# Closing the block of engine programs without draining the Pool engine's DMA queues

**Profiler page.** The page is one execution under the profiler, slowest core; times in us unless marked ns, Lnnn a source line. Parts: engine busy times, 40 slices in busy tenths (PEclk is TensorE's granted clock), DMA queues, the critical chain, the costliest instruction groups (busy, mean ns, idle before and its releaser), DMA issues.

```text
span 1036.7 us, 18125 instructions
## 1 busy us (share of the span) xinstructions
PE 976.9 (94%) x6148; PEld 843.2 (81%) x6149; DVE 309.1 (30%) x749; ACT 354.7 (34%) x728; POOL 302.2 (29%) x318
## 2 busy tenths in 40 slices
PE   4799999999999999999999999993999999999993
PEld 3688888889888888888888989872888888888872
DVE  4421323223232322332333212542532422222221
ACT  4655433343343343343344223330322322222220
POOL 4667122322322222232332232221222222222211
PEclk9899999999999999999999999986999999999997
DMA  7821021421431312242150011320511111111111
GB/s 265 315 79 61 18 76 54 55 77 50 60 73 43 67 45 77 56 53 77 54 55 16 32 42 61 106 38 21 204 44 52 33 41 41 41 41 41 41 42 31
DMA packets 31257, 69.35 MB, mean 67 GB/s; under 512 B 5343, under 2 KB 9439, under 8 KB 31168
## 3 DMA queue, kind: packets, MB, share of 16 engines
q1 hardware_dynamic: 22064, 48.29, 18.0%
q0 software_dynamic: 5904, 13.57, 4.2%
q10 hardware_dynamic: 3200, 6.34, 2.0%
HBM read 55.43 MB, written 13.02 MB: 66 GB/s over the span
## 4 chain that ended last, share of the span: by engine, by line
PE 88%; DMA 6%; issue 1%; DVE 1%; ACT 1%; POOL 1%; SPq 0%; POOLq 0%; ACTq 0%; DVEq 0%
PE bank L1257 26%; PE bank L1243 25%; PE bank L1454 13%; PE bank L1323 13%; DMA token_lists<-token,slot 3%; PE bank L1228 2%; PE bank L1204 2%; DMA q_in<-q_t 2%; PE bank L1465 2%; PE bank L1288 2%; PE bank L1214 1%; PE bank L1312 1%; PE bank L1271 1%; DVE row_sum L884 0%; ACT q_bd L633 0%
## 5 line engine op out<-in xcount | busy, mean ns | idle before, releaser
L558 POOL TENSOR_TENSOR g_lo<-g_raw,g_hi 128x384 fp32r<-128x384 f32 x128 | 131.3, 1026 | 414.6 <-ACT g_hi L767 403.0
L730 ACT ACTIVATE sig<-bank 128x384 f32<-128x384 f32 x128 | 62.8, 491 | 351.2 <-PE bank L1243 351.1
L900 DVE SCALAR_TENSOR_TENSOR g_raw<-sig,bank 128x384 f32<-128x384 f32 x128 | 70.9, 554 | 365.3 <-ACT sig L730 360.1
L1243 PE MATMUL bank<-x_hi,w_hi 128*128 128x384 f32 x512 | 177.4, 346 | 0.1
L1243 PE MATMUL bank<-x_lo,w_hi 128*128 128x384 f32 x512 | 171.7, 335 | 1.5 <-issue 1.5
L1243 PE MATMUL bank<-x_hi,w_lo 128*128 128x384 f32 x512 | 172.8, 338 | 0.0
L1257 PE MATMUL bank<-w_hi,g_hi 128*128 128x512 f32 x384 | 156.7, 408 | 2.1 <-POOL g_lo L558 2.1
L1257 PE MATMUL bank<-w_hi,g_lo 128*128 128x512 f32 x384 | 151.2, 394 | 0.0
L1257 PE MATMUL bank<-w_lo,g_hi 128*128 128x512 f32 x384 | 150.9, 393 | 0.0
L1243 PEld LDWEIGHTS bank<-x_hi,w_hi 128*128 128x128 f32 x512 | 96.3, 188 | 5.6 <-POOL x_lo L482 0.4
L1243 PEld LDWEIGHTS bank<-x_lo,w_hi 128*128 128x128 f32 x512 | 96.4, 188 | 3.2
(11 more groups left out here) (165 smaller groups left out, 1254.4 us busy)
## 6 DMA issues: line engine op xcount, KB each, us to landing
k_in<-k_ctx SPq DMA_DIRECT2D x32, 384.0 KB, 4.4
v_in<-v_ctx SPq DMA_DIRECT2D x32, 384.0 KB, 3.2
w_raw<-w SPq DMA_DIRECT2D x8, 1024.0 KB, 5.3
token_rows<-y_sb ACTq DMA_DIRECT2D x8, 774.0 KB
q_in<-q_t SPq DMA_DIRECT2D x32, 192.0 KB, 3.2
w_raw<-w_in SPq DMA_DIRECT2D x4, 1024.0 KB, 6.9
w_raw<-w_out SPq DMA_DIRECT2D x4, 1024.0 KB, 8.5
list_id<-token_lists POOLq DMA_DIRECT2D x28, 0.5 KB, 2.3
```

The lines of the kernel that those rows point to most:

```text
L558: eng.tensor_tensor(g_lo[:, f % 2, :], g_raw[:, f % 2, :], g_hi[:, f % 2, :].bitcast(F32), ALU.subtract).then_inc(g_split, 1)
L730: eng.activation(sig[:, f % 2, :], h_bank[f % 2][:, 0:BLOCK], ACT.Tanh, scale=0.5)\
L900: eng.scalar_tensor_tensor(out=g, in0=s, scalar=1.0, in1=h_bank[f % 2][:, 0:BLOCK], op0=ALU.add, op1=ALU.mult).then_inc(g_done, 1)
L1243: mm = eng.matmul(h_bank[f % 2][:, 0:BLOCK], a, b, start=(k == 0 and n == 0), stop=(k == KC - 1 and n == 2))
```

**Starting point.**

| | us |
|---|---|
| median of three runs | 1037.0 |
| lowest and highest run | 1035.72, 1037.22 |
| the profiled execution | 1038.32 |
| its span, from the first to the last instruction | 1036.7 |
| PE busy in it | 976.9 |
| POOL busy in it | 302.2 |

**Reference program.**

```python
# attention: 4 x 8 heads, 768 positions, 64 wide; chunks of 32 with 16 left, 8 right, 8 memory keys
scores = scale * np.matmul(q_c, k_full.transpose(0, 1, 3, 2))
a = np.exp(scores - np.max(scores, axis=-1, keepdims=True))
out[:, :, c_start:c_end] = np.matmul(a / (np.sum(a, axis=-1, keepdims=True) + 1e-09), v_full)
# dense layer: x is 3072 x 512, w_in 512 x 2048, w_out 2048 x 512
h = x @ w_in
x = (h * (1.0 / (1.0 + np.exp(-h)))) @ w_out
# experts: 8 of 512 x 1024 and 1024 x 512
e_idx = np.argmax(x @ w_gate + modality_bias[modality_id], axis=1)
for e in range(E):
    mask = e_idx == e
    out[mask] = gate_w[mask, None] * (np.maximum(x[mask] @ w1[e], 0.0) @ w2[e])
```

**Patch.**

```diff
-        block = ctx.enter_context(nc.Block())
+        block = ctx.enter_context(nc.Block(no_gpsimd_drain=True))
```

**Effect.** Run time went down by 0.83%.

| | before | after |
|---|---|---|
| median, us | 1037.11 (1035.72 to 1037.56, 4 runs) | 1028.37 (1027.79 to 1029.28, 4 runs) |
| the profiled execution, us | 1038.32 | 1028.19 |
| its span, us | 1036.7 | 1026.5 |
| time outside its span, us | 1.62 | 1.69 |

The ratio is 0.9917, with a 95% interval of 0.9904 to 0.9929: the changed kernel is 8.7 us faster by the medians (7.4 to 10.0 us by the interval), where 8.7 us were forecast.

A forecast was written before the change was run, and what follows sets the result against it. PE was taken to bound the body, with POOL's closing drain then fully exposed. Removing it (-8.72 us, barrier form 0, time outside the span unchanged) took the median from 1037.0 to 1028.3 us, range 1026.3 to 1030.8.

The forecast's parts named there:

- Where the time is: Closing barrier: POOL's drain, 8722 ns, lies fully exposed behind the body, so its removal counts in full, minus 8.72 us.
- The landing: End of body: last scatter, issued at 1023.56, lands 4.0 us later at 1027.56, and sets the end once the drain goes.
- The form of the barrier: Closing barrier without POOL's drain: a replacement or changed message exchange costs minus 0.2 to plus 0.3 us, taken as 0.
- What the drain does: POOL's closing drain: looks up each of 106 issued DMAs, landed or not, at 80.5 ns each, above a 188 ns base.
- Done elsewhere, outside the span: Behind the program: the runtime's own drain takes 8.72 us, outside part 10.3 us, time 1037.0; chance 0.11 with next-execution rival.
- Done by the opening drain of the next execution: Kernel start: kept entries lengthen the opening drain from 188 ns to 8.7 us, time 1037.0; chance 0.11 with outside-the-span rival.
- the slower case: Kernel start: delayed opening puts the half-clock stretch on dense products, costing 5.1 us more, time 1042.1; chance 0.04.
- Smaller gain by look-ups at the issue: Body: POOL's issues take over look-ups, 106 times 80.5 ns, nearly all hidden; partial return, 1028.3 to 1030.5 us, inside forecast's range.
- The range: Measured time: 1026.3 to 1030.8 us, for unknown costs and run spread below, partial return and run spread above.

The follow-up runs named there:

- the kernel that keeps its closing drain: Kernel before, closing drain kept, plus a POOL drain at every fourth tile: 1023.76 us against 1033.43, and again 1024.17 against 1033.66.
- the ladder: Separate small program, not the kernel: twelve blocks with different POOL DMA counts, each with its own barrier; drains took 46 ns plus 81.6 ns per DMA.
- the ladder's L82: Block of that small program with no DMA of its own and none owed, but a fill beside its drain: 611 ns.
- the ladder's block of 160: Block of that small program with 160 small POOL DMAs: POOL stood still 9.07 us after 113 issues; the drain took 3876 ns.
- The drain by hand: Kernel after, with one drain written as POOL's last instruction: 1033.11 us against 1033.60 of the kernel before, ratio 0.9997; the drain took 8722 ns.
- the ladder's L77: Block of that small program with no DMA, behind a block of 32 DMAs without the POOL drain: its drain took 3217 ns.
- The run with 64 more: 64 more small POOL DMAs in the last attention block: 1031.31 us added to the kernel before, 1024.06 to the kernel after; unchanged kernel before 1033.60.
- the early drain: Kernel before, closing drain kept, plus one POOL drain ahead of the tile loop's last turns: 1029.47 us, ratio 0.9965; early drain 8.87 us, closing 396 ns.

**Why the prediction was right.**

**Where the time is.** The step that mattered was to read the rows of L87, as the timeline and the chain show nothing behind 1024.56. The drain was fully exposed, and it was worth its full length: 8.72 us by the row, 8.74 by the medians, 8.72 brought back by hand. The interval of the measurement is 7.4 to 10.0 us, so that the last digits agree is luck; that the row comes back to the nanosecond, and the time with it, is not.

**The landing.** The prediction put it at 1027.56 from the longest landing time, on the assumption that the last scatter was the longest to land; the branch at 1027.6 spoke for it, and the wait's own row gives the same. In the kernel after it took 3.2 us. That is the spread between executions: in two later profiles of the kernel after it was 3.4 and 3.7, and in the two of the kernel that keeps its closing drain 3.2.

**The form of the barrier.** Bounded by -0.2 and +0.3 us, taken as 0. From POOL's branch to the release it is 0.3 us in the kernel after (1026.2 to 1026.5). Before, it was 0.2 from the branch to the drain's start and 0.2 from the drain's end to the release. The bounds held. That the other engines' messages would get in the way was priced at nothing, with 0.9 us of room (1027.6 minus 1026.7). In the profiled execution that room was used up: DVE comes to the barrier at 1026.2, together with POOL, so a barrier message of DVE at 1026.3 is already as late as POOL. That cost nothing here, but in this execution a faster landing would have won nothing: DVE, whose last instruction of work ends at 1021.65, takes 4.5 us to get there, in loop and branch instructions and the gaps between them (the longest is 2.6 us). In the two later profiles of the same kernel, DVE came 0.4 and 0.7 us ahead of POOL's branch (1021.9 and 1022.3, 1020.1 and 1020.8).

**What the drain does.** The estimate of 80.5 ns for each of 106 DMAs was right in kind and nearly in size, 81.6 measured. The base was off: the 188 ns of the opening drain were taken as the empty price, which is 46 ns; the opening drain stands behind fills, and with a fill beside it the ladder's L82 took 611. That the price is the same for DMAs that haven't landed was not tried by itself; nearly all had landed before each of the drains above. The estimate lacked the limit that the ladder's block of 160 ran into; that this kernel's 106 DMAs stay below it was luck, as no row of the kernel before told of it.

**The rivals.** *Done elsewhere, outside the span:* 10.3 us were named, 1.69 are there. The drain by hand leaves it at 1033.51 - 1031.9 = 1.6 us as well. *Done by the opening drain of the next execution:* in the kernel after it is

```profile
L1518 POOLq DRAIN  x1: 188/188/188, 0.5 to 0.5; - x1
```

as in the earlier trace rows. None of the four executions shows 8.7 us more. Inside one execution the debt is handed on, as the ladder's L77 shows; that it isn't handed on from one execution to the next is what the 188 ns say if another execution stood ahead of this one, which was not tried by itself. Whether something behind the program clears the entries stays open; the measured time doesn't hold it. With the delay falls the slower case, which needed it: the stretch from 27.0 to 37.3 us in the kernel after is again at a granted clock of 0.50, the level of 1.2 GHz, with PE busy for 5.24 us (5.62 before). As to the Trainium skill, "VectorE: DVE Perf Modes", section "The DRAIN you can't avoid", and its 12 ns for a drain of the runtime: what comes behind the program shows no more than 1.7 us here, and a drain of POOL inside the program took anything from 41 to 8869 ns, by the DMAs owed and the fill beside it. *Smaller gain by look-ups at the issue:* something like it is real in another form: POOL pauses at an issue, not at each one but when many DMAs have gathered, and the next drain is shorter by most or all of them. With 106 DMAs this kernel stays below that point, as the drain found all 106. The run with 64 more reached it and hid 2.0 us. *The range:* the low end, 1026.3, is lower than the terms named for it give (1028.3 - 0.2 - 1.3 = 1026.8), and the 1030.5 of the partial return has no working; the result needed neither.

**What to carry to other kernels.**

Behind the last busy instruction of a timeline, ask for the rows of the closing barrier: queue instructions like a drain aren't busy time, and here one was 0.8% of the kernel. If POOL issues many DMAs and waits for each of them by its semaphore anyway, its drain at the end is worth 46 ns and some 82 ns for each DMA since the last drain (measured up to 106), and can be left out, as far as the few executions here show; or it can be kept and paid in parts where POOL idles, with enough room behind it that its next DMA isn't late. A large part at one place near the end is the wrong way, as the early drain shows.

**What was not expected of the hardware.**

The cost of a POOL drain doesn't grow without end: after 113 small DMAs in a row POOL paused for 9.07 us by itself and the next drain found 47 and not 160. In the kernel with 64 more, the pause was 2.0 us and some 82 entries were gone. 9.07 us for 113 are 80 ns each, near the drain's 81.6, but 2.0 us for 82 are 24 ns each, so there is no common price. Waiting for landings explains a part of the 9.07 at most: the last of the 113 was issued at 177.8 and landed within 8.0 us, by 185.8, while the pause lasted until 187.45, and no packet started moving in it after 179.3. What POOL does in the pause, and why 82 and not all 115 were taken off, is open.
